# Attention and two MoE layers on one core: narrow products with one stationary operand merged, their halves added on VectorE

## The chip, the cores and the metric

One NeuronCore of a Trainium2 chip runs the whole program in one launch. The metric is the device time of that launch in microseconds (us), as the median of several executions. The engines are PE (TensorE: matmuls, with the loading of the stationary operand shown apart as PEld), DVE (VectorE), ACT (ScalarE), POOL (GpSimd) and SP (SyncE, which here only issues transfers). L842 is line 842 of the kernel before.

## The reference

```python
def mab(q, kv):                         # attention with keys = values
    s = scale * (q @ kv.transpose(0, 2, 1)); s = s - s.max(-1, keepdims=True)
    a = np.exp(s); a /= a.sum(-1, keepdims=True) + 1e-09
    return a @ kv
h = mab(I, x)                           # I: 32 inducing points, x: 2 x 11456 x 128
x = mab(x, h).reshape(22912, 128)
# layer 1: 8 experts, router by cosine with expert_emb, divided by tau
# layer 2: 8 experts, router x @ w_gate + modality_bias[modality_id]
idx = np.argmax(logits, axis=1)
gate = softmax(logits)[arange, idx]
out[mask_e] = gate[mask_e, None] * (np.maximum(x[mask_e] @ w1[e], 0.0) @ w2[e])    # w1: 128 x 1024, w2: 1024 x 128
```

Both layers choose one expert for each of the 22912 tokens.

## The kernel before

A first stage reads x, turns it, and computes the attention of the inducing points, and prepares the weights. It stores x, turned and split in two float16 halves (high and low), in HBM. The main stage then takes the 22912 tokens in 46 chunks of 500 (4 groups `j` of 125). It is a software pipeline: step `c` works on layer 2 of chunk `c`, the second router of chunk `c+1`, layer 1 of chunk `c+2`, the attention output and first router of chunk `c+3`, and the attention scores of chunk `c+4`. `all_steps` writes steps -4 to -1 and 42 to 45 out, and steps 0 to 41 are 42 turns of one loop. In the stretches shown here each chunk needs one expert for each layer, so a step has 16 **units** of work, 0 to 7 of layer 2 and 8 to 15 of layer 1.

A unit is one block of 128 of the 1024 hidden features. It goes through three engines:

- PE, `up`: the product into one of four PSUM banks (`ups[u % 4]`): three matmuls of 500 columns in layer 2 (L1278), one in layer 1 (L1268).
- ACT, L574: relu, written as the float16 high part `hhi`. DVE, L842: the low part `hlo`, from the bank and `hhi`. It then raises `lo_done`.
- PE, `down`: three matmuls of 500 columns that use `hhi` and `hlo` (L1255).

PE issues `up` of units 0 to 3, then for each unit k: wait for `lo_done` of unit k, `down` of k, `up` of k+4, and then the tasks that are hung on unit k. For the last two units (14 and 15) the wait is already for the last `hlo`, that of unit 15 (L1218).

The small work of the other chunks is a table of tasks by unit on every engine, each run behind that unit's own instruction. On PE: the first router after unit 1, the second router `second_router` after 2, `scores` after 7, `counts` after 8, the turning of the result after 12. On DVE (it works strictly in that order): `second_logits` after 4, `norm` after 5, `first_logits` and `differences` after 6, `ranks` after 7, `score_max` after 9, `score_diff` and `present` after 10, `largest` after 11, `make_flags` after 12, the loading of the flags after 14. On ACT: the exponentials of the scores (`exps`) after 13.

Three small products on PE matter here. All keep their stationary operand (the tokens, 125 or 128 columns of the array) and move something narrow past it:

- `scores` (L1326): for each group j, high x times high H, high x times low H, low x times high H, all added in the same 32 columns of the PSUM bank `SM`: 12 products of 32 columns.
- `second_router` (L1314): the same with y and the 2 x 8 columns of `wg16`: 12 products of 8 columns.
- `counts` (L1336): a column of ones times the one-hot choice of 125 tokens (16 columns), 4 products added in `TB`. `present` (L1011) makes of it the flags by which all engines later find the expert.

DVE reads their results: `second_logits` (L919, which waits for `logits_done`), `score_max` (L1000), `score_diff` (L1005) and `present` (L1011). Every DVE instruction that uses the result of the one before waits for a semaphore that this one raises (`seen`, L895).

## Time and profile before

| | |
|---|---|
| time, median of 3 runs | 1113.78 us (1111.64 to 1118.79) |
| the profiled execution's own time | 1112.48 us |
| its span in the trace | 1110.7 us |
| PE busy | 997.2 us, 90% of the span |
| DVE busy | 764.1 us, 69% |
| ACT busy | 679.1 us, 61% |
| POOL busy | 245.9 us, 22% |
| mean granted clock of PE | 0.96 of full speed |
| first stage, until about | 200 us |
| the 42 turns of the loop | from 217.5 to 1026.4 us |

Busy time of matmuls counts their whole latency, so neighbouring ones overlap: for PE the start times say more than the busy time. In a row of the timeline, the first number is the start, the second the time from the first start to the last end of the instructions merged in it. An instruction of DVE is often shown to start before the one in front of it has ended (by 0.08 to 0.09 us) where it doesn't need its result. The time in brackets at a row's end is idle time ahead of it, with what ended it.

### The profile page before, as it was taken

The numbers are of one execution on the slowest core, as the hardware profiler recorded it, in microseconds if no ns is written. First come the engines' busy times: TensorE is split into PE (matmuls) and PEld (weight loads), VectorE is DVE, ScalarE is ACT, GpSimd is POOL, SyncE is SP. The second block draws the span as 40 slices with busy tenths as digits, with TensorE's granted clock in tenths as the row PEclk, the third lists the DMA queues.
The fourth block names the chain that finished last, engine by engine and source line by source line (L and its number), as shares of the span: only waits on it lengthen the run. The fifth ranks groups of instructions, "written<-read, shape, count | busy, mean of one in ns | idle before, by whom it ended". The sixth has DMA issues, their size and how long they took to land.

```text
span 1110.7 us, 28227 instructions
## 1 busy us (share of the span) xinstructions
PE 997.2 (90%) x6551; PEld 509.5 (46%) x6551; DVE 764.1 (69%) x2224; ACT 679.1 (61%) x1660; POOL 245.9 (22%) x461
## 2 busy tenths in 40 slices
PE   5556484799999999999999999999999999999896
PEld 4344231354545544454554454554555455444342
DVE  3555485577777867677777867777776867777562
ACT  3433173476666666676666667676666666676553
POOL 2759911111111111111111111111111111111000
PEclk9888596999999999999999999999999999999998
DMA  9999371001010101101000100101010100100000
GB/s 197 307 295 295 129 236 40 13 20 33 23 28 28 28 28 28 28 19 31 24 28 28 28 28 24 32 19 30 26 28 28 28 28 20 35 19 22 20 12 20
DMA packets 50140, 64.69 MB, mean 58 GB/s; under 512 B 8346, under 2 KB 36546, under 8 KB 50094
## 3 DMA queue, kind: packets, MB, share of 16 engines
q1 hardware_dynamic: 50094, 64.11, 20.3%
q8 instruction: 25, 0.41, 0.2%
q14 instruction: 21, 0.17, 0.1%
HBM read 40.55 MB, written 23.55 MB: 58 GB/s over the span
## 4 chain that ended last, share of the span: by engine, by line
PE 82%; DMA 8%; POOL 4%; issue 3%; DVE 2%; ACT 1%; SPq 1%; ACTq 0%; POOLq 0%; DVEq 0%
PE y L1255 43%; PE up L1278 22%; PE up L1268 7%; DMA GW<-in_x 3%; DMA wraw<-in_moe_w 2%; PE y L1342 2%; POOL wraw L452 1%; PE TB L1302 1%; DMA x_turned<-GW 1%; PE SM L1326 1%; POOL W1B L456 1%; PE SM L1314 1%; PE up L1194 1%; PE TB L1290 1%; PE TB L1336 1%
## 5 line engine op out<-in xcount | busy, mean ns | idle before, releaser
L842 DVE SCALAR_TENSOR_TENSOR hlo<-up,hhi 128x500 f16<-128x500 f32 x736 | 490.5, 672 | 203.9 <-ACT hhi L574 201.1
L574 ACT ACTIVATE hhi<-up 128x500 f16<-128x500 f32 x736 | 415.7, 585 | 143.6 <-PE up L1268 77.1
L1278 PE MATMUL up<-ytb,W1B 128*128 (+1 forms) x1104 | 274.5, 378 | 18.4 <-issue 16.0
L1255 PE MATMUL y<-hhi,W2A 128*128 128x500 f16 x736 | 217.5, 377 | 1.1 <-DVE hlo L842 1.1
L1255 PE MATMUL y<-hhi,GW 128*128 128x500 f16 x736 | 216.0, 374 | 0.4 <-DVE hlo L842 0.4
L1278 PEld LDWEIGHTS up<-ytb,W1B 128*128 x1104 | 108.0, 98 | 154.6 <-issue 45.4
L1268 PE MATMUL up<-E4T,GW 128*128 (+1 forms) x368 | 138.7, 380 | 0.0
L1255 PE MATMUL y<-hlo,W2A 128*128 128x500 f16 x368 | 138.2, 376 | 0.0
L1255 PE MATMUL y<-hlo,GW 128*128 128x500 f16 x368 | 137.5, 374 | 0.0
L494 POOL TENSOR_TENSOR st<-ss,root 125x4 f32<-125x4 f32 x46 | 46.8, 1018 | 371.7 <-ACT TB L606 371.7
L467 POOL CAST E<-ex 125x256 f16<-125x256 f32 x46 | 18.2, 396 | 363.5 <-ACT ex L621 363.5
L1255 PEld LDWEIGHTS y<-hhi,W2A 128*128 x736 | 67.9, 97 | 67.2 <-issue 16.1
L1255 PEld LDWEIGHTS y<-hhi,GW 128*128 x736 | 64.8, 97 | 65.5 <-issue 20.9
L629 ACT ACTIVATE yout<-y,coef 125x128 f32<-125x128 f32 x184 | 52.6, 369 | 33.6 <-PE y L1342 33.6
L606 ACT ACTIVATE TB<-TB 125x128 f32<-125x128 f32 x184 | 48.7, 265 | 28.8 <-PE TB L1302 28.8
L702 DVE SCALAR_TENSOR_TENSOR GW<-up,GW 128x500 f16<-128x500 f32 x46 | 29.5, 675 | 44.7 <-ACT GW L512 44.6
L599 ACT ACTIVATE E4T<-TB 128x500 f16 (+1 forms) x46 | 27.0, 587 | 51.8 <-PE TB L1290 51.8
L1115 PE MATMUL up<-ident,GW 125*128 125x125 f32 x184 | 28.8, 304 | 31.9 <-DMA GW<-in_x 30.3
L1268 PEld LDWEIGHTS up<-E4T,GW 128*128 x368 | 36.0, 98 | 42.2 <-issue 1.6
L512 ACT ACTIVATE GW<-up 128x500 f16<-128x500 f32 x46 | 25.3, 588 | 47.3 <-PE up L1115 43.5
L1255 PEld LDWEIGHTS y<-hlo,GW 128*128 x368 | 35.6, 97 | 37.4 <-issue 0.3
L1255 PEld LDWEIGHTS y<-hlo,W2A 128*128 x368 | 35.9, 98 | 35.1 <-issue 0.8
(168 smaller groups left out, 1103.4 us busy)
## 6 DMA issues: line engine op xcount, KB each, us to landing
wraw<-in_moe_w SPq DMA_DIRECT2D x24, 512.0 KB, 4.3
xth<-x_turned SPq DMA_DIRECT2D x46, 250.0 KB, 2.6
out<-yout SPq DMA_DIRECT2D x46, 250.0 KB
x_turned<-GW SPq DMA_DIRECT2D x10, 1000.0 KB, 13.8
GW<-in_x SPq DMA_DIRECT2D x10, 960.0 KB
W1B<-in_moe_w SPq DMA_DIRECT2D x8, 512.0 KB, 11.6
x_turned<-GW SPq DMA_DIRECT2D x2, 750.0 KB, 9.8
GW<-in_x SPq DMA_DIRECT2D x2, 720.0 KB
```

Source lines behind the costliest of these rows:

```text
L494: nc.gpsimd.tensor_tensor(st[:, 2, :], ss[:, :], root[0:TQ, :], ALU.pow).then_inc(s["norm_ready"], 1)
L512: nc.scalar.activation(xT[:, slot, 0:CT], ups[g % 3][:, 0:CT], ACT.Copy, scale=S_X).then_inc(s["hi_ready"], 1)
L574: nc.scalar.activation(hhi[:, (u % UP) * CT:(u % UP + 1) * CT], ups[u % UP][:, 0:CT], ACT.Relu).then_inc(s["hi_done"], 1)
L599: nc.scalar.activation(E4T[:, bass.ds(parity(p) * CW, CT)].rearrange("k (j q) -> k j q", q=TQ), TB16[:, 0:TJ * (TQ + 1)].rearrange("k (j q ...
L606: ins = nc.scalar.activation(TB[0:TQ, j * C:(j + 1) * C], TB[0:TQ, j * C:(j + 1) * C], ACT.Square, accum_out=ss[:, j:j + 1])
L629: ins = nc.scalar.activation(yout[:, j * C:(j + 1) * C], y2[0:TQ, j * C:(j + 1) * C], ACT.Copy, scale=coef[:, bass.ds(parity(c) * TJ + j, 1)])
L702: nc.vector.scalar_tensor_tensor(xT[:, slot, CT:2 * CT], ups[g % 3][:, 0:CT], S_X, xT[:, slot, 0:CT], ALU.mult, ALU.subtract).then_inc(s[" ...
L842: nc.vector.scalar_tensor_tensor(hlo[:, o:o + CT], ups[u % UP][:, 0:CT], 0.0, hhi[:, o:o + CT], ALU.max, ALU.subtract).then_inc(s["lo_done ...
L1115: ins = nc.tensor.transpose(ups[g % 3][:, j * TQ:(j + 1) * TQ], xr[0:TQ, q % XR_N, k, j * C:(j + 1) * C], ident[0:TQ, 0:TQ])
L1255: ins = mm(y[:, 0:CT], W[:, bass.ds(woff + (fb * 2 * C + o), C)], h[:, k * CT:(k + 1) * CT], start=opens and fb == 0 and n == 0, stop=fb = ...
L1268: return mm(ups[k][:, 0:CT], G[:, bass.ds(goff + fb * P, P)], E4T[:, bass.ds(eoff, CT)], start=True, stop=True)
L1278: ins = mm(ups[k][:, 0:CT], W1B[:, bass.ds(woff + (wl * F + fb * P), P)], ytb[:, bass.ds(yoff + yl * CW, CT)], start=n == 0, stop=n == 2)
```

## The change

`scores`: for each j the high x now meets both halves of H in one product of 64 columns (the high and the low half of H lie side by side now, `HT16` is laid out `[P, NB, 2, M]`), and the low x meets the high half in a product of 32 columns that is added to the first half of the 64. That makes 8 products where there were 12, and 64 columns in PSUM for each j where there were 32. `second_router`: the same, 8 products (16 and 8 columns) where there were 12. `counts`: one product of 64 columns where there were 4 of 16; the four groups stay apart in PSUM.

VectorE adds what PE added before, by three instructions more in each step: `second_logits` first reduces 125 x 64 of PSUM to the 125 x 32 of `lgs`; `score_max` first reduces 125 x 256 of PSUM to the 125 x 128 of `scs` (the maximum and the difference then read `scs` in SBUF); `present` first reduces 1 x 64 of PSUM to the 1 x 16 of `cnt`. Each is a `tensor_reduce` with add, and the next instruction waits for its result. The positions in `SM` move (`S1`, `S2`), and the counts of semaphore steps in a chunk become 12 and 3.

```diff
-        HT16 = sb("HT16", [P, 2, NB * M], f16)
+        HT16 = sb("HT16", [P, NB, 2, M], f16)
-        CJ, CF, CG = 11, 2, 5
+        CJ, CF, CG = 12, 3, 5
+        S1, S2 = 2 * TJ * M, 2 * TJ * M + TJ * NE
...
-                    lg = SM[0:TQ, 160:160 + TJ * NE].rearrange("q (j e) -> q j e", e=NE)
-                    tell(nc.vector.scalar_tensor_tensor(u[:, 0, :, :], lg, 1.0 / (S_Y1 * S_G),
+                    lg = SM[0:TQ, S2:S2 + 2 * TJ * NE].rearrange("q (j h e) -> q j e h", e=NE, h=2)
+                    tell(nc.vector.tensor_reduce(lgs[:, :, :], lg, X, ALU.add), "router_steps")
+                    seen("router_steps")
+                    tell(nc.vector.scalar_tensor_tensor(u[:, 0, :, :], lgs[:, :, :], 1.0 / (S_Y1 * S_G),
...
                 def score_max():
-                    sc = SM[0:TQ, 0:TJ * M].rearrange("q (j m) -> q j m", m=M)
+                    sc = SM[0:TQ, 0:2 * TJ * M].rearrange("q (j h m) -> q j m h", h=2, m=M)
                     v.wait_ge(s["chunk_scores"], q + 1)
-                    nc.vector.tensor_reduce(mx[:, :], sc, X, ALU.max).then_inc(s["chunk_max"], 1)
+                    nc.vector.tensor_reduce(scs[:, :, :], sc, X, ALU.add).then_inc(s["chunk_sums"], 1)
+                    v.wait_ge(s["chunk_sums"], q + 1)
+                    nc.vector.tensor_reduce(mx[:, :], scs[:, :, :], X, ALU.max).then_inc(s["chunk_max"], 1)
...
                 def present():
                     v.wait_ge(s["counts_done"], J + 1)
+                    tell(nc.vector.tensor_reduce(
+                        cnt[:, :, :], TB[0:1, 0:2 * TJ * NE].rearrange("a (l j e) -> a l e j", l=2, j=TJ), X,
+                        ALU.add), "flag_steps")
+                    seen("flag_steps")
...
                     for j in range(TJ):
-                        o = 160 + j * NE
-                        for n, (yl, wl) in enumerate(((0, 0), (0, 1), (1, 0))):
-                            ins = mm(SM[:, o:o + NE], ytb[:, bass.ds(yo + (yl * CW + j * TQ), P)],
-                                     wg16[:, wl * NE:(wl + 1) * NE], start=n == 0, stop=n == 2)
+                        o = S2 + j * 2 * NE
+                        for yl, width in ((0, 2 * NE), (1, NE)):
+                            ins = mm(SM[:, o:o + width], ytb[:, bass.ds(yo + (yl * CW + j * TQ), P)], wg16[:, 0:width],
+                                     start=yl == 0, stop=yl == 1)
...
                     for j in range(TJ):
-                        for n, (xl, hl) in enumerate(((0, 0), (0, 1), (1, 0))):
+                        for xl, width in ((0, 2 * M), (1, M)):
                             o = xl * CT + j * TQ
-                            ins = mm(SM[:, j * M:(j + 1) * M], xth[:, o:o + P],
-                                     HT16[:, hl, :][:, bass.ds(bounded(pe, b * M, (NB - 1) * M), M)], start=n == 0,
-                                     stop=n == 2)
+                            ins = mm(SM[:, j * 2 * M:j * 2 * M + width], xth[:, o:o + P],
+                                     HT16f[:, bass.ds(bounded(pe, b * (2 * M), (NB - 1) * 2 * M), width)],
+                                     start=xl == 0, stop=xl == 1)
...
-                    for j in range(TJ):
-                        ins = mm(TB[0:1, 0:2 * NE], ones16[0:TQ, :], oneh[:, :, j, :], start=j == 0, stop=j == TJ - 1)
+                    ins = mm(TB[0:1, 0:2 * TJ * NE], ones16[0:TQ, :], oneh[:, :, :, :].rearrange("q l j e -> q (l j e)"),
+                             start=True, stop=True)
```

On PE, in the loop's body, from the end of the scores to the counts (`SM<-HT,xth` are the scores, `y<-` the `down` of unit 8, `up<-` the `up` of unit 12, `TB<-oneh,ones` the counts). Before:

```order
L1326 MATMUL SM<-HT,xth 128x32
L1326 ISA
L1326 MATMUL SM<-HT,xth 128x32 x11
L1218 REGISTER_ALU
L1255 ISA
L1255 MATMUL y<-hhi,W2A 128x500
L1255 ISA
L1255 MATMUL y<-hhi,W2A 128x500
L1255 MATMUL y<-hlo,W2A 128x500
L1268 ISA
L1268 MATMUL up<-E4T,GW 128x500
L1336 MATMUL TB<-oneh,ones 1x16 x4
```

Of the change, with the last pair of the four in the scores:

```order
L1339 MATMUL SM<-HT,xth 128x64
L1339 MATMUL SM<-HT,xth 128x32
L1231 REGISTER_ALU
L1268 ISA
L1268 MATMUL y<-hhi,W2A 128x500
L1268 ISA
L1268 MATMUL y<-hhi,W2A 128x500
L1268 MATMUL y<-hlo,W2A 128x500
L1281 ISA
L1281 MATMUL up<-E4T,GW 128x500
L1348 MATMUL TB<-oneh,ones 1x64
```

No instruction has changed its place there; twelve score products have become four pairs, and the four of the counts have become one.

On DVE, behind `hlo` of unit 4, the logits of the second router (`u` and `LG` are the scaled logits and the logits with the bias). Before:

```order
L842 SCALAR_TENSOR_TENSOR hlo<-up,hhi 128x500 [waits hi_done]
L919 ISA [waits gate_steps,logits_done]
L919 SCALAR_TENSOR_TENSOR u<-SM,c 125x32
L895 REGISTER_ALU [waits bias_ready]
L925 TENSOR_TENSOR LG<-u,bt 125x32 [waits router_steps]
L840 REGISTER_ALU
L842 SCALAR_TENSOR_TENSOR hlo<-up,hhi 128x500 [waits hi_done]
```

Of the change:

```order
L847 SCALAR_TENSOR_TENSOR hlo<-up,hhi 128x500 [waits hi_done]
L924 TENSOR_REDUCE lgs<-SM 125x32 [waits gate_steps,logits_done]
L900 REGISTER_ALU
L926 ISA [waits router_steps]
L926 SCALAR_TENSOR_TENSOR u<-lgs,c 125x32
L900 REGISTER_ALU [waits bias_ready]
L932 TENSOR_TENSOR LG<-u,bt 125x32 [waits router_steps]
L845 REGISTER_ALU
L847 SCALAR_TENSOR_TENSOR hlo<-up,hhi 128x500 [waits hi_done]
```

The wait for the router's products now stands on the reduction, and the register instruction that works out the place of `c1` waits for the reduction's result.

On DVE, behind `hlo` of unit 9, the maximum and difference of the scores and the flags. Before:

```order
L842 SCALAR_TENSOR_TENSOR hlo<-up,hhi 128x500 [waits hi_done]
L1000 TENSOR_REDUCE mx<-SM 125x4 [waits chunk_scores]
L840 REGISTER_ALU
L842 SCALAR_TENSOR_TENSOR hlo<-up,hhi 128x500 [waits hi_done]
L1005 TENSOR_TENSOR dd<-SM,mx 125x128 [waits chunk_max]
L1011 SCALAR_TENSOR_TENSOR fl<-TB,numbers 1x32 [waits counts_done]
L840 REGISTER_ALU
L842 SCALAR_TENSOR_TENSOR hlo<-up,hhi 128x500 [waits hi_done]
```

Of the change:

```order
L847 SCALAR_TENSOR_TENSOR hlo<-up,hhi 128x500 [waits hi_done]
L1007 TENSOR_REDUCE scs<-SM 125x128 [waits chunk_scores]
L1009 TENSOR_REDUCE mx<-scs 125x4 [waits chunk_sums]
L845 REGISTER_ALU
L847 SCALAR_TENSOR_TENSOR hlo<-up,hhi 128x500 [waits hi_done]
L1013 TENSOR_TENSOR dd<-scs,mx 125x128 [waits chunk_max]
L1019 TENSOR_REDUCE cnt<-TB 1x16 [waits counts_done]
L900 ISA
L1023 SCALAR_TENSOR_TENSOR fl<-cnt,numbers 1x32 [waits flag_steps]
L845 REGISTER_ALU
L847 SCALAR_TENSOR_TENSOR hlo<-up,hhi 128x500 [waits hi_done]
```

Two reductions have come in, ahead of `hlo` of units 10 and 11, each with a wait of the next instruction for it.

## Rows read from the trace of the kernel before

**Rows 1.** The page, part 1: busy us (share of the span) xinstructions.

```profile
PE 997.2 (90%) x6551; PEld 509.5 (46%) x6551; DVE 764.1 (69%) x2224; ACT 679.1 (61%) x1660; POOL 245.9 (22%) x461
```

**Rows 2.** Chain that ended last: start us, us, what; the loop's first turn and last.

```profile
217.53 2.70 PE up L1278 x12
...
1007.22 2.70 PE up L1278 x12
```

**Rows 3.** Timeline of PE in the loop, units 3 to 11, with the small products.

```profile
609.73 0.44 PE L1314 MATMUL SM<-wg,ytb 128*128 128x8 f16 x12
610.03 0.58 PE L1255 MATMUL y<-hhi,GW 128*128 128x500 f16 x2
...
612.98 0.58 PE L1255 MATMUL y<-hhi,GW 128*128 128x500 f16 x2
...
613.61 0.37 PE L1268 MATMUL up<-E4T,GW 128*128 x1
613.95 0.59 PE L1255 MATMUL y<-hhi,GW 128*128 128x500 f16 x2
...
614.80 0.46 PE L1326 MATMUL SM<-HT,xth 128*128 x12
615.25 0.59 PE L1255 MATMUL y<-hhi,W2A 128*128 128x500 f16 x2
...
616.20 0.25 PE L1336 MATMUL TB<-oneh,ones 125*1 125x16 f16 x4
...
618.07 0.58 PE L1255 MATMUL y<-hhi,W2A 128*128 128x500 f16 x2
```

**Rows 4.** Timeline of DVE in the same turn, from the second router's logits on.

```profile
610.33 0.19 DVE L919 SCALAR_TENSOR_TENSOR u<-SM,c 125x32 f32<-125x32 f32 x1 [0.39 <-PE SM L1314]
...
612.74 0.22 DVE L950 TENSOR_REDUCE mx<-LG 125x8 f32<-125x64 f32 x1
613.00 0.23 DVE L952 TENSOR_TENSOR ld<-LG,mx 125x64 f32<-125x64 f32 x1
613.14 0.67 DVE L842 SCALAR_TENSOR_TENSOR hlo<-up,hhi 128x500 f16<-128x500 f32 x1
...
614.45 1.26 DVE L842 SCALAR_TENSOR_TENSOR hlo<-up,hhi 128x500 f16<-128x500 f32 x2
615.62 0.28 DVE L1000 TENSOR_REDUCE mx<-SM 125x4 f32<-125x128 f32 x1
615.82 0.67 DVE L842 SCALAR_TENSOR_TENSOR hlo<-up,hhi 128x500 f16<-128x500 f32 x1
...
616.69 0.66 DVE L842 SCALAR_TENSOR_TENSOR hlo<-up,hhi 128x500 f16<-128x500 f32 x1
...
618.17 1.40 DVE L842 SCALAR_TENSOR_TENSOR hlo<-up,hhi 128x500 f16<-128x500 f32 x2
619.74 0.68 DVE L842 SCALAR_TENSOR_TENSOR hlo<-up,hhi 128x500 f16<-128x500 f32 x1 [0.16 <-ACT hhi L574]
```

**Rows 5.** Timeline of PE at the end of that turn and the start of the next.

```profile
621.67 0.37 PE L1255 MATMUL y<-hlo,W2A 128*128 128x500 f16 x1
622.11 0.59 PE L1278 MATMUL up<-ytb,W1B 128*128 x2
```

**Rows 6.** Line L919 at 610 us: DVEq is DVE's sequencer; duration ns min/median/max, starts.

```profile
L919 DVEq FUSED_REGOPS  x1: 71/71/71, 610.2 to 610.2; - x1
```

**Rows 7.** Groups of DVE by shape, 200 us to the end: busy us, mean ns, idle before.

```profile
L842 DVE SCALAR_TENSOR_TENSOR hlo<-up,hhi 128x500 f16<-128x500 f32 x728 | 485.2, 672 | 202.5 <-ACT hhi L574 199.7
...
L904 DVE TENSOR_REDUCE st<-ex 125x4 f32<-125x128 f32 x44 | 10.3, 235 | 0.0
...
L1018 DVE TENSOR_REDUCE fmax<-fl 1x4 f32<-1x32 f32 x46 | 7.5, 164 | 0.0
```

**Rows 8.** The same view, before 205 us.

```profile
L721 DVE TENSOR_REDUCE up<-y 128x1 f32<-128x501 f32 x6 | 4.1, 682 | 0.3
L783 DVE TENSOR_REDUCE mT<-SM 2x32 f32<-2x128 f32 x1 | 0.3, 279 | 0.0
```

More of the change, by code:

```diff
@@ L149, in attention_two_moe_kernel @@
         mx = sb("mx", [TQ, TJ])
+        scs = sb("scs", [TQ, TJ, M])
         dd = sb("dd", [TQ, TJ, M])
@@ L155, in attention_two_moe_kernel @@
         u = sb("u", [TQ, 2, TJ, NE])
+        lgs = sb("lgs", [TQ, TJ, NE])
+        cnt = sb("cnt", [1, 2, NE])
         LG = sb("LG", [TQ, 2, TJ, NE])
@@ L194, in attention_two_moe_kernel @@
             "up_done hi_done lo_done pass_done ranks_spread input_kept masked "
-            "chunk_loaded chunk_scores chunk_max chunk_dif chunk_exp "
+            "chunk_loaded chunk_scores chunk_sums chunk_max chunk_dif chunk_exp "
             "e4_hi_ready e4_ready e4_transposed e4t_ready "
@@ L807, in _ @@
             assert n[0] == D_HT
-            nc.vector.tensor_copy(HT16[:, 0, :], HT[:, :]).then_inc(s["ht16_ready"], 1)
+            HTb = HT[:, :].rearrange("c (b m) -> c b m", m=M)
+            nc.vector.tensor_copy(HT16[:, :, 0, :], HTb).then_inc(s["ht16_ready"], 1)
             v.wait_ge(s["ht16_ready"], 1)
-            nc.vector.tensor_tensor(HT16[:, 1, :], HT[:, :], HT16[:, 0, :], ALU.subtract).then_inc(s["ht16_ready"], 1)
+            nc.vector.tensor_tensor(HT16[:, :, 1, :], HTb, HT16[:, :, 0, :], ALU.subtract).then_inc(s["ht16_ready"], 1)
             for k in range(NB + 4 * NE):
@@ L942, in first_logits @@
                     tell(nc.vector.tensor_tensor(LG[:, 0, :, :],
-                                                 SM[0:TQ, 128:128 + TJ * NE].rearrange("q (j e) -> q j e", e=NE),
+                                                 SM[0:TQ, S1:S1 + TJ * NE].rearrange("q (j e) -> q j e", e=NE),
                                                  st[:, 5, :].unsqueeze(2).to_broadcast([TQ, TJ, NE]), ALU.mult),
@@ L997, in score_max @@
                 def score_max():
-                    sc = SM[0:TQ, 0:TJ * M].rearrange("q (j m) -> q j m", m=M)
+                    sc = SM[0:TQ, 0:2 * TJ * M].rearrange("q (j h m) -> q j m h", h=2, m=M)
                     v.wait_ge(s["chunk_scores"], q + 1)
-                    nc.vector.tensor_reduce(mx[:, :], sc, X, ALU.max).then_inc(s["chunk_max"], 1)
+                    nc.vector.tensor_reduce(scs[:, :, :], sc, X, ALU.add).then_inc(s["chunk_sums"], 1)
+                    v.wait_ge(s["chunk_sums"], q + 1)
+                    nc.vector.tensor_reduce(mx[:, :], scs[:, :, :], X, ALU.max).then_inc(s["chunk_max"], 1)
                 def score_diff():
-                    sc = SM[0:TQ, 0:TJ * M].rearrange("q (j m) -> q j m", m=M)
                     v.wait_ge(s["chunk_max"], q + 1)
-                    nc.vector.tensor_tensor(dd[:, :, :], sc, mx[:, :].unsqueeze(2).to_broadcast([TQ, TJ, M]),
+                    nc.vector.tensor_tensor(dd[:, :, :], scs[:, :, :], mx[:, :].unsqueeze(2).to_broadcast([TQ, TJ, M]),
                                             ALU.subtract).then_inc(s["chunk_dif"], 1)
@@ L1035, in dve_step @@
                     3: when(l1 or l2, factors) + when(rx, inverse),
-                    4: when(ry, second_logits) + when(joint and not ry, lambda: skip(2)),
+                    4: when(ry, second_logits) + when(joint and not ry, lambda: skip(3)),
                     5: when(rx, norm) + when(joint and not rx, lambda: skip(4)),
@@ L1203, in _ @@
             H4f = H4[:, :, :].rearrange("k b c -> k (b c)")
+            HT16f = HT16[:, :, :, :].rearrange("c b h m -> c (b h m)")
             def load_flags(c):
@@ L1299, in first_router @@
                         w = E4T[:, bass.ds(eo + j * TQ, P)]
-                        lg = mm(SM[:, 128 + j * NE:128 + (j + 1) * NE], w, H4f[:, bass.ds(b * (C + NE) + C, NE)],
+                        lg = mm(SM[:, S1 + j * NE:S1 + (j + 1) * NE], w, H4f[:, bass.ds(b * (C + NE) + C, NE)],
                                 start=True, stop=True)
```

2 lines of the change are left out of this document (1 added, 1 removed).

## The prediction

> **What bounds the kernel now.** The page comes first: PE is busy 90% of the span, DVE 69% [rows 1]. That looks like a kernel in which PE is short and DVE has room, but it is an average. The chain of waits says how the time is made up: `up` of unit 0 starts at 217.53 us in the loop's first turn and at 1007.22 us in its last, so a turn takes (1007.22 - 217.53) / 41 = 19.26 us, 42 times, and 42 x 19.26 = 809 us of the 1110.7 [rows 2]. Whatever the change does to one turn counts 42 times.
>
> So one turn is read in the timelines. On PE a matmul of 500 columns follows the one before by 0.21 us (612.98 to 613.61 for three). `down` of unit 7 should therefore start at 613.61 + 0.21 = 613.82 us; it starts at 613.95 [rows 3]. On DVE `hlo` of unit 7 ends at 613.14 + 0.67 = 613.81 us [rows 4]: PE waited for it, and starts a `down` 0.14 us after the `hlo` it waits for. The same at unit 8: `hlo` ends at 614.45 + 0.67 = 615.12 us (two of them follow each other by 1.26 - 0.67 = 0.59 us), `down` starts at 615.25, though the scores in front of it were through at about 614.80 + 12 x 0.025 = 615.10 [rows 3, 4]. PE is busy, and is held by DVE all the same.
>
> Why is DVE late there? It waited for the second router's products until 610.33 us [rows 4], and from then on it runs with nothing between its instructions until after `hlo` of unit 13. Only the last two are held by others: units 13 and 14 are shown as one row from 618.17 us, and unit 15 starts at 619.74, where three in a row would have put it at 618.17 + 2 x 0.59 = 619.35. DVE has **0.39 us of slack** in the whole stretch from 610.33 us to the turn's end [rows 4]. Its other idle time (part of the 202.5 us before `hlo`, [rows 7]) lies ahead of 610 us and helps nobody here.
>
> The end of the turn then hangs on that last `hlo`. It ends at 619.74 + 0.68 = 620.42 us; PE's wait for it stands before `down` of unit 14. The next turn starts at 622.11 us, 1.69 us after this `hlo`, while the last matmul of the turn started at 621.67, so the array was free at 621.88 [rows 4, 5]. PE's instruction stream has to pass the wait, the register work of two units and the loop's branches before `up` of unit 0, and it did not start on them before the wait let it. I read this as: next turn = end of the last `hlo` + 1.69 us.
>
> **The change, part by part.** What PE saves. From the first router product to the next `down` 0.30 us pass (609.73 to 610.03), 0.025 for each of the 12, and the row's 0.44 leave 0.44 - 11 x 0.025 = 0.165 for the latency of the last [rows 3]. 16 columns need less than 0.025 us (0.21 x 16/500), so 4 fewer save 0.10 us. Scores: 12 in 0.46 us, the same pace; 64 columns need 0.21 x 64/500 = 0.027 us, so 4 x 0.027 + 4 x 0.025 stand against 0.30, a saving of 0.09. Counts: 4 in 0.25 us, again 0.025 apart, become one, about 0.07. Together 0.26 us of a turn, 11 us of the run, if nothing but PE counted. It can't be more: nothing else is taken away.
>
> What DVE pays. First the price of a reduction. From PSUM, 128 elements take 0.28 us (L1000), 501 take 0.682: 0.0011 us an element [rows 4, 8]. It makes no difference there that 32 results are written with a stride between the elements instead of 4 without (0.279, [rows 8]). So 256 elements take 0.28 + 128 x 0.0011 = 0.42, 64 take 0.22 (as L950 in SBUF, [rows 4]), and 64 elements of one partition 0.164 + 32 x 0.0011 = 0.20 [rows 7]. An instruction that needs the result in front of it starts 0.04 us after its end (612.74 + 0.22 to 613.00, [rows 4]).
>
> - `second_logits`: the last router product ends at 609.73 + 0.44 = 610.17 us, and `u` starts at 610.33, 0.16 later, of which 0.12 is the register instruction that starts at 610.2 [rows 3, 4, 6]. In the change the reduction can start 0.04 after the products and runs 0.22; then 0.04 of wait, and the same 0.12 of the register instruction, since it now waits for the reduction: 0.42 instead of 0.16. The router is 0.10 earlier. DVE is **0.16 us later** from here on.
> - `score_max`: now 0.42 + 0.04 + the maximum of 125 x 128 in SBUF. That one is between 0.235 (L904, SBUF, [rows 7]) and 0.28 (L1000, [rows 4]); I take 0.26. `hlo` of unit 10 starts 0.20 after L1000 [rows 4], 0.08 before its end. So 0.42 + 0.04 + 0.26 - 0.08 - 0.20 = **0.44 us**.
> - `present`: 0.20 + 0.04 = **0.24 us**. The difference reads SBUF in place of PSUM; I count nothing for that.
>
> Sum on DVE: 0.16 + 0.44 + 0.24 = 0.84 us. 0.39 of it goes into the slack, and 0.45 us push the last `hlo`, and with it the next turn. In the change the path runs router, DVE from there to the end, next turn: PE's saving on scores and counts is off it, and that on the router is already in the 0.16. Does the slack stay whole? `up` of unit 15 also moves, since `hlo` of unit 11 comes 0.84 later. It now ends at 616.69 + 0.66 = 617.35 us and `down` of unit 11 starts at 618.07, so with the 0.14 between them it has 0.58 us to spare [rows 3, 4]. That `down` and the `up` of unit 15 behind it move by 0.84 - 0.58 = 0.26 us, and the last `hlo` could start 0.26 later than now, which is less than 0.45. So DVE's own row decides.
>
> 42 turns x 0.45 = 18.9 us. The steps outside the loop are few, four of them lack one or the other task, and their PE saving is as small; I count nothing for them. The profiled execution took 1112.48 us, 1.3 us below the median of the runs shown (1113.78), so 1112.48 + 18.9 = 1131.4, and I say 1131.
>
> Bounds. With 0.235 for the maximum and 0.39 for the reduction of 256 (shorter than the slope says), the push is 0.39: 1129. If a reduction with many results pays for each write as for each read (no row shows 128 results; L783 with 32 speaks against it), `scs` takes 0.42 + 0.13 and `lgs` 0.22 + 0.03: a push of 0.61, 1138. From below: if both reductions on 125 partitions hid half of their time, the push is about 0.2, 1121.
>
> The Trainium skill (VectorE: DVE Perf Modes, The TRN2 errata) gives (120 + elements) cycles from PSUM and (58 + elements) from SBUF, at 0.96 GHz. By it the reductions take 0.39, 0.19 and 0.19 us and the maximum 0.19, the sum is 0.70 and the time 1112.5 + 42 x 0.31 = 1125.5, an estimate. The trace doesn't agree for small ones: 64 elements in SBUF take 0.22 [rows 4], where it gives 0.13. The same page (Rules for kernel authors) advises to keep the count of VectorE's operations small; this change raises it by three.
>
> **The rivals.** (1) *Forecast, 0.66:* DVE's chain from the second router on sets the turn, push 0.30 to 0.58, 1125 to 1137. For it: the waits at units 7 and 8, and the gapless row. (2) *The reductions are cheap, 0.16:* they overlap with their neighbours, or cost less than the slope, and the push is 0 to 0.30: 1112 to 1125, likeliest 1121. Against it: each has its next instruction waiting for it. (3) *The other side, 0.06: PE's saving gets through.* One mechanism: the added 0.84 us stays below the slack of 0.39 us, that is, more than half of it is not on DVE's path, and then `up` of unit 15 comes earlier by the router's 0.10 and the counts' 0.07, and the turn shrinks by 0.17: 1112.5 - 7 = 1105. It decides below 0.39. For it: DVE is only 69% busy [rows 1]; against it: where the slack lies. (4) *Dear reductions, 0.12:* writes are paid too, or the later `hlo` hold ACT and PE up more than counted, 1137 to 1145.
>
> **How the numbers follow.** Predicted is the likeliest, 1131. Left out may be 2 in 10: below 1119 lie (3) and a part of (2), above 1141 a part of (4). What this kernel's measurement can tell from no change is about 1%, 11 us, that is a push of 0.27 us. Faster by over 1% would need more than the whole 0.26 us of PE: 0.02. Slower by over 1%: (1), (4) and none of the rest but its edge, 0.78. The rest, 0.20, is (2) and (3).
>
> **What would show it.** Right: a turn of 19.7 us in the chain; `u` starts 0.76 us after the first router product, not 0.60; no idle time ahead of the last two `hlo` on DVE, whose idle time before `hlo` shrinks by under 0.4 us a turn only; a gap on PE ahead of `down` of unit 11, and the next turn 1.69 us after the last `hlo`; PE's rows of scores, router and counts shorter by the 0.09, 0.10 and 0.07 us. Wrong: a turn below 19.4 us; or idle time on DVE still ahead of unit 15 while the turn is longer, which would put the cause on PE or ACT; or durations of the reductions away from 0.42, 0.22 and 0.20. The likeliest error is the tail: if PE's stream could pass the branches early, the turn would start 0.2 us sooner and the push shrink to about 0.25.

## The result and the profile after

| | before | after |
|---|---|---|
| time, median (lowest to highest) | 1113.34 us (1111.64 to 1118.79), 4 runs | 1140.53 us (1139.45 to 1146.78), 4 runs |
| ratio, 95% interval | | 1.0247 (1.0196 to 1.0299) |
| the profiled execution's own time | 1112.48 us | 1139.45 us |
| span in the trace | 1110.7 us | 1137.5 us |
| a turn of the loop | 19.26 us | 19.75 us |

The change makes the kernel 27 us slower. Forecast was 1131 us with a range of 1119 to 1141. Of the executions behind the numbers below, one of e4 took 1706.96 us at a mean granted clock of 0.56 and is left out of its median.

The page of the changed kernel, part 1 (busy us, share of the span, instructions). PE has 512 instructions fewer than in [rows 1] and DVE 140 more; the shares hardly move.

```profile
PE 1005.0 (88%) x6039; PEld 499.6 (44%) x6039; DVE 795.4 (70%) x2364; ACT 674.8 (59%) x1660; POOL 246.0 (22%) x461
```

The chain of the changed kernel that ended last, with the first and the last `up` of unit 0 in the loop (start us, us, what), against [rows 2]: (1032.98 - 223.22) / 41 = 19.75 us.

```profile
223.22 2.70 PE up L1291 x12
...
1032.98 2.70 PE up L1291 x12
```

Groups of DVE by shape in the changed kernel, 200 us to the end (busy us, mean ns | idle before), against [rows 7]:

```profile
L847 DVE SCALAR_TENSOR_TENSOR hlo<-up,hhi 128x500 f16<-128x500 f32 x732 | 482.5, 671 | 191.5 <-ACT hhi L578 191.5
L1007 DVE TENSOR_REDUCE scs<-SM 125x128 f32<-125x256 f32 x43 | 17.8, 415 | 0.0
L1009 DVE TENSOR_REDUCE mx<-scs 125x4 f32<-125x128 f32 x43 | 12.3, 286 | 1.5
...
L924 DVE TENSOR_REDUCE lgs<-SM 125x32 f32<-125x64 f32 x46 | 10.3, 225 | 10.1 <-PE SM L1327 10.1
L1019 DVE TENSOR_REDUCE cnt<-TB 1x16 f32<-1x64 f32 x46 | 9.5, 206 | 1.5 <-PE TB L1348 1.3
```

The timeline of DVE in a turn of the changed kernel (start us, time from the first start to the last end, idle time ahead in brackets), against [rows 4]:

```profile
625.53 0.23 DVE L924 TENSOR_REDUCE lgs<-SM 125x32 f32<-125x64 f32 x1 [0.17 <-PE SM L1327]
625.91 0.19 DVE L926 SCALAR_TENSOR_TENSOR u<-lgs,c 125x32 f32<-125x32 f32 x1 [0.16 <-DVE lgs L924]
...
631.19 0.41 DVE L1007 TENSOR_REDUCE scs<-SM 125x128 f32<-125x256 f32 x1
631.64 0.29 DVE L1009 TENSOR_REDUCE mx<-scs 125x4 f32<-125x128 f32 x1
631.84 0.67 DVE L847 SCALAR_TENSOR_TENSOR hlo<-up,hhi 128x500 f16<-128x500 f32 x1
...
632.62 0.20 DVE L1019 TENSOR_REDUCE cnt<-TB 1x16 f32<-1x64 f32 x1
632.86 0.18 DVE L1023 SCALAR_TENSOR_TENSOR fl<-cnt,numbers 1x32 f32<-1x32 f32 x1
...
634.45 1.89 DVE L847 SCALAR_TENSOR_TENSOR hlo<-up,hhi 128x500 f16<-128x500 f32 x3
```

The last row is the point: the last three `hlo` are one row of 1.89 us, where [rows 4] has a pair and then unit 15 with 0.16 us of idle time ahead. Back to back they would take 2 x 0.59 + 0.67 = 1.85 us, so 0.04 us of idle time are left in the row, and the slack is used up but for that.

A turn starts with `up` of unit 0; times in a turn are counted from there. That start on PE in the turn of [rows 3, 4] before:

```profile
602.85 2.70 PE L1278 MATMUL up<-ytb,W1B 128*128 x12
```

The timeline of PE in the turn of the changed kernel: its start, the `down` of units 7 and 8 (the scores between them), the counts, the `down` of units 9 and 11, and the turn's end, against [rows 3, 5]:

```profile
618.27 2.70 PE L1291 MATMUL up<-ytb,W1B 128*128 x12
...
629.52 0.59 PE L1268 MATMUL y<-hhi,GW 128*128 128x500 f16 x2 [0.22 <-DVE hlo L847]
...
630.37 0.37 PE L1339 MATMUL SM<-HT,xth 128*128 x8
630.82 0.59 PE L1268 MATMUL y<-hhi,W2A 128*128 128x500 f16 x2
...
631.77 0.19 PE L1348 MATMUL TB<-oneh,ones 125*1 125x64 f16 x1
631.89 0.59 PE L1268 MATMUL y<-hhi,W2A 128*128 128x500 f16 x2
...
633.38 0.37 PE L1281 MATMUL up<-E4T,GW 128*128 x1
633.79 0.59 PE L1268 MATMUL y<-hhi,W2A 128*128 128x500 f16 x2
...
637.55 0.37 PE L1268 MATMUL y<-hlo,W2A 128*128 128x500 f16 x1
638.01 1.23 PE L1291 MATMUL up<-ytb,W1B 128*128 x5
```

The scores take 0.37 us instead of 0.46, and `down` of unit 8 comes no sooner for it. Ahead of `down` of unit 11 PE now stands still for 633.79 - 633.38 - 0.21 = 0.20 us. The last `hlo` ends at 634.45 + 1.89 = 636.34 us, and the next turn starts 1.67 us later, at 638.01.

### The profile page after: what moved, and what is told of

It reads as the page before. It is cut to its first block, busy times and chain, and to the rows that moved or that the text cites. A ratio compares the mean times of both kernels' runs of the same rounds, so it can differ in the third digit from the quotient of the medians.

```text
span 1137.5 us, 27385 instructions
## 1 busy us (share of the span) xinstructions
PE 1005.0 (88%) x6039; PEld 499.6 (44%) x6039; DVE 795.4 (70%) x2364; ACT 674.8 (59%) x1660; POOL 246.0 (22%) x461
## 4 chain that ended last, share of the span: by engine, by line
PE 71%; DMA 7%; issue 7%; DVE 7%; POOL 4%; ACT 3%; SPq 1%; DVEq 0%; ACTq 0%; POOLq 0%
PE y L1268 36%; PE up L1291 21%; PE up L1281 4%; DMA GW<-in_x 4%; DVE hlo L847 3%; ACT hhi L578 2%; DMA wraw<-in_moe_w 2%; PE y L1355 2%; POOL wraw L456 1%; PE TB L1315 1%; DMA x_turned<-GW 1%; POOL W1B L460 1%; PE TB L1303 1%; PE up L1206 1%; DVE mx L957 1%
## 5 line engine op out<-in xcount | busy, mean ns | idle before, releaser
L847 DVE SCALAR_TENSOR_TENSOR hlo<-up,hhi 128x500 f16<-128x500 f32 x736 | 485.2, 671 | 191.7 <-ACT hhi L578 191.7
L578 ACT ACTIVATE hhi<-up 128x500 f16<-128x500 f32 x736 | 410.8, 585 | 152.8 <-PE up L1281 90.9
L598 ACT ACTIVATE ytb<-y 128x500 f32 (+1 forms) x46 | 27.0, 587 | 43.7 <-PE y L1268 43.7
```

What stands on the lines that cost most here:

```text
L578: nc.scalar.activation(hhi[:, (u % UP) * CT:(u % UP + 1) * CT], ups[u % UP][:, 0:CT], ACT.Relu).then_inc(s["hi_done"], 1)
L598: nc.scalar.activation(ytb[:, bass.ds(parity(t) * 2 * CW, CT)], y1[:, 0:CT], ACT.Copy, scale=S_Y).then_inc(s["yhi_ready"], 1)
L847: nc.vector.scalar_tensor_tensor(hlo[:, o:o + CT], ups[u % UP][:, 0:CT], 0.0, hhi[:, o:o + CT], ALU.max, ALU.subtract).then_inc(s["lo_done ...
```

## The experiments

Each is the kernel before with the edit that is shown, unless it says otherwise. "Turn" is the median distance of the loop's turns in the profiled execution. From the second turn on, the turns of one kernel agree within 0.03 us; the first is longer, by 0.03 us in the changed kernel's first profile, 0.13 before and 1.4 to 3.0 in the twelve other profiles (why, see e12). The medians of the kernel before, on the same chip as each group, were 1114.18 (e1 to e4), 1116.31 (e5 to e8) and 1115.55 us (e9 to e12).

| | turn | less 19.26 | median us | ratio, 95% interval |
|---|---|---|---|---|
| e1 router merged | 19.42 | +0.16 | 1115.83 | 1.0004 (0.9979 to 1.0029) |
| e2 scores merged | 19.55 | +0.29 | 1122.3 | 1.0082 (1.0054 to 1.0109) |
| e3 counts merged | 19.20 | -0.06 | 1106.97 | 0.9934 (0.9913 to 0.9955) |
| e4 change, additions left out | 19.08 | -0.18 | 1113.2 | 0.9976 (0.9949 to 1.0002) |
| e5 dose late | 19.43 | +0.17 | 1123.45, one run | |
| e6 dose early | 19.45 | +0.19 | 1122.23, one run | |
| e7 tasks earlier | 18.98 | -0.28 | 1108.77 | 0.9928 (0.9897 to 0.9959) |
| e8 wait later | 19.03 | -0.23 | 1101.74 | 0.9859 (0.9826 to 0.9892) |
| e9 = e7 + e8 | 18.79 | -0.47 | 1096.91 | 0.9831 (0.9799 to 0.9863) |
| e10 change + e7 + e8 | 20.05 | +0.79 | 1149.58 | 1.0303 (1.0269 to 1.0337) |
| e11 counts merged + e7 + e8 | 19.18 | -0.08 | 1107.77 | 0.9926 (0.9900 to 0.9952) |
| e12 change again | 19.73 | +0.47 | 1141.6 | 1.0228 (1.0197 to 1.0259) |

### The three parts apart: e1, e2, e3

e1 takes over only the router's part of the change:

```diff
-                        for n, (yl, wl) in enumerate(((0, 0), (0, 1), (1, 0))):
+                        for yl, width in ((0, 2 * NE), (1, NE)):
...
+                    tell(nc.vector.tensor_reduce(lgs[:, :, :], lg, X, ALU.add), "router_steps")
+                    seen("router_steps")
```

> Only the second router is merged (8 products for 12, with its reduction on VectorE); scores and counts are as before. Theory A (the turn is the later of two paths: PE's, which waits for hlo of units 7 and 8, and VectorE's, which has 0.39 us of slack before the last hlo): VectorE is 0.17 us later from the router on, units 7 and 8 have no slack, so PE and with it the up of unit 15 move by 0.17: a turn of 19.26 + 0.17 = 19.43 us, about 7 us in all. Theory B (every microsecond added to VectorE costs the turn the same share, 0.49 of 0.87 us as in the full change): 19.26 + 0.10 = 19.35. Theory C (PE's saving counts, VectorE is hidden): 19.16.

Measured: a turn of 19.42 us. The reduction and its wait cost DVE 0.16 us (by that much `hlo` of unit 7 starts later in the turn), and all of it lengthens the turn, though 0.39 us of slack lie at the turn's end. The slack lies behind the last `up`. The added work sits ahead of units 7 and 8, where PE waits for DVE (`down` of unit 7 starts 613.95 - 602.85 = 11.10 us after the turn's start before, 629.52 - 618.27 = 11.25 in the changed kernel), so it delays the last `up` as well.

e2 takes over only the scores' part:

```diff
-                        for n, (xl, hl) in enumerate(((0, 0), (0, 1), (1, 0))):
+                        for xl, width in ((0, 2 * M), (1, M)):
...
+                    nc.vector.tensor_reduce(scs[:, :, :], sc, X, ALU.add).then_inc(s["chunk_sums"], 1)
+                    v.wait_ge(s["chunk_sums"], q + 1)
```

> Only the scores are merged (8 products for 12, scs is reduced on VectorE); router and counts as before. Theory A: 0.45 us more on VectorE after unit 9, where only the slack of 0.39 and the 0.58 to 0.60 us of units 10 and 11 are touched: a turn of 19.26 + 0.06 = 19.32 us, 3 us in all. Theory B: 19.26 + 0.25 = 19.51, 11 us. Theory C: 19.17.

Measured: 19.55 us, far from the 19.32 of the theory of the slack. The timeline of e2 shows why (DVE and POOL at the flags):

```profile
627.14 0.40 POOL L468 CAST E<-ex 125x256 f16<-125x256 f32 x1 [7.48 <-ACT ex L622]
627.17 0.38 DVE L1026 CAST flags<-fmax 1x2 int32<-1x2 f32 x1
```

A conversion of two numbers takes DVE 0.38 us. In the kernel before it takes 0.146 us in the same place of the loop. It ends 0.01 us after POOL's `CAST`, as if held until POOL was through. The groups of DVE by shape, 200 us to 1020 us, say that it is so throughout e2 (mean 371 ns; the kernel before has 146 ns there, the changed one 152):

```profile
L1026 DVE CAST flags<-fmax 1x2 int32<-1x2 f32 x42 | 15.6, 371 | 0.0
```

With it the sum closes: 0.45 for the scores + 0.23 for the held conversion - 0.39 of slack = 0.29 us. It closes this well because two small terms cancel: the last `hlo` starts 0.33 us later, not 0.29 (here it waits for ACT, as in the changed kernel; see the part on the prediction), and the next turn follows it 0.04 us sooner (1.65 us, not 1.69). The Trainium skill (SBUF — State Buffer, Who interferes with whom) says that VectorE and GpSimd share a pair of ports as an exclusive lock, that a `cast` of VectorE can ask for it, and that the one that comes second waits for the whole instruction of the other; it says that `tensor_reduce` never does. The trace agrees on the conversion. On the reductions e2 shows nothing, since none of them runs beside POOL there; in the changed kernel `lgs` begins beside a 1.02 us instruction of POOL in every turn and takes 225 ns, so it isn't held.

e3 takes over only the counts' part:

```diff
-                    for j in range(TJ):
-                        ins = mm(TB[0:1, 0:2 * NE], ones16[0:TQ, :], oneh[:, :, j, :], start=j == 0, stop=j == TJ - 1)
+                    ins = mm(TB[0:1, 0:2 * TJ * NE], ones16[0:TQ, :], oneh[:, :, :, :].rearrange("q l j e -> q (l j e)"),
+                             start=True, stop=True)
...
+                    tell(nc.vector.tensor_reduce(
+                        cnt[:, :, :], TB[0:1, 0:2 * TJ * NE].rearrange("a (l j e) -> a l e j", l=2, j=TJ), X,
+                        ALU.add), "flag_steps")
```

> Only the counts are merged (1 product for 4, cnt is reduced on VectorE). Theory A: 0.25 us more on VectorE is under the slack of 0.39, PE saves 0.06 behind unit 8 on the path to the up of unit 15: a turn of 19.20 us, 2 to 3 us less in all. Theory B: 19.26 + 0.14 = 19.40, 6 us more. Theory C: 19.20.

Measured: 19.20 us, so this part alone makes the loop 42 x 0.06 = 2.5 us shorter (the rest of its 7 us lies outside the loop, see e12). Its 0.25 us on DVE come behind unit 10, fit into the slack of 0.39, and PE's 0.06 us get through. The three parts apart give +0.16 + 0.29 - 0.06 = 0.39 us, together 0.49: they share one slack, and of e1 to e3 and the change only e2 has the held conversion.

### The additions left out: e4

The changed kernel without the three reductions: DVE reads the first of the halves or groups, so the low half of the router's and scores' products and three of the four groups of the counts are computed and not used. (So that the first group lies in front, the product of the counts takes its columns in another order.)

```diff
-                    nc.vector.tensor_reduce(scs[:, :, :], sc, X, ALU.add).then_inc(s["chunk_sums"], 1)
-                    v.wait_ge(s["chunk_sums"], q + 1)
-                    nc.vector.tensor_reduce(mx[:, :], scs[:, :, :], X, ALU.max).then_inc(s["chunk_max"], 1)
+                    nc.vector.tensor_reduce(mx[:, :], sc[:, :, :, 0], X, ALU.max).then_inc(s["chunk_max"], 1)
```

> All three products merged as in the change, but VectorE adds nothing: it reads the first half of the router's and the scores' columns and the first group's counts, with as many instructions as before (so the low parts and three of four groups are missing from the result). Theory A: without the added 0.87 us the slack is whole and PE's saving on router (0.10) and counts (0.06) gets through, that on the scores does not, since unit 8 waits for hlo: a turn of 19.10 us, 6.5 us less. If PE's saving is worth nothing anywhere: 19.26. If all of it counts: 19.01. The loop starts 5.7 us later in the full change than before; if that comes from the merged products or the place of HT16 and not from the added instructions, it shows here too, at about 223 us instead of 217.5.

Measured: 19.08 us. The cheaper products are worth 0.18 us of a turn when DVE adds nothing, not the 0.25 by which they shorten PE's rows, and the loss of the loop's turn is all in the additions: 19.75 - 19.08 = 0.67 us. The second question of the expectation is answered too: the loop begins at 218.35 us here, not at 223, so neither the merged products nor the place of `HT16` make it late.

### Where DVE has slack: e5, e6

The same useless reduction of 125 x 128 in SBUF, three times behind `hlo` of unit 13 (0.58 us), or once behind unit 4 (0.19 us):

```diff
+                def extra():
+                    for k in range(3):
+                        nc.vector.tensor_reduce(dum[:, k, :], ident[0:TQ, :].rearrange("q (j m) -> q j m", j=4), X, ALU.max)
...
+                    13: when(joint, extra),
```

> The kernel before, with three reductions of 125 x 128 (of the identity, into a scratch tile that nobody reads) more on VectorE behind hlo of unit 13, behind the flags, so that only the slack ahead of the last hlo is touched. Each occupies VectorE for about 0.20 us, 0.60 together. Theory A (0.39 us of slack there, everything above is paid in full): the turn grows by 0.60 - 0.39 = 0.21 us, to 19.47. Theory B (each microsecond costs the turn 0.49/0.87 of itself wherever it stands): +0.34, 19.60.

> The kernel before, with one such reduction (0.20 us) behind the second router's logits, after unit 4, where VectorE's gapless stretch begins and PE waits for hlo of units 7 and 8. Theory A: no slack on that path, the turn grows by the whole 0.20 us, to 19.46, though it is a third of the work of the other dose. If only the slack at the end counted: 19.26. Theory B: +0.11, 19.37.

Measured: 0.58 us late cost 0.17 us of a turn (the last `hlo` is 0.19 us later), so 0.39 us went into slack; 0.19 us early cost 0.19 us. The end of the turn in e5, DVE (the three move what follows by 624.35 - 623.77 = 0.58 us, and the last two `hlo` are one row):

```profile
623.77 0.65 DVE L1034 TENSOR_REDUCE dum<-ident 125x4 f32<-125x128 f32 x3
624.35 1.24 DVE L843 SCALAR_TENSOR_TENSOR hlo<-up,hhi 128x500 f16<-128x500 f32 x2
```

### What gates the turn's end: e7, e8, e9

e7 puts two tasks of PE one unit earlier, e8 lets PE wait for the last `hlo` only before `down` of unit 15, e9 does both:

```diff
-                         7: when(xq, scores), 8: when(joint, counts), 12: when(l2, out_transposes)}
+                         6: when(xq, scores), 7: when(joint, counts), 12: when(l2, out_transposes)}
...
-                    pe.wait_ge(s["lo_done"], base + (k + 1 if k < len(us) - 2 else len(us)))
+                    pe.wait_ge(s["lo_done"], base + (k + 1))
```

> The kernel before, with PE's tasks moved up by a unit: scores behind unit 6 in place of 7, counts behind unit 7 in place of 8. Theory A: PE waits 0.13 us for hlo of unit 7 and 0.15 for hlo of unit 8; with the scores (0.30) ahead of unit 7 and the counts (0.27) between 7 and 8 that work falls into the waits. The down of unit 8 stays where it is (VectorE's chain sets it), what came behind it is earlier by the counts' 0.27 us: a turn of 18.99 us, 11 us less in all; VectorE's slack of 0.39 covers it. If the waits at 7 and 8 are none of the turn's limits: 19.26.

> The kernel before, with PE's wait for the last hlo moved from ahead of the down of unit 14 to ahead of that of unit 15 (each down waits for its own hlo). Theory A: the next turn starts 1.69 us after the last hlo because PE's instruction stream must pass what stands behind that wait; with two register instructions (0.25 us) fewer behind it, the next turn starts at most 0.22 us earlier (then the array itself is the limit, 0.21 us after the last matmul's start): a turn of 19.04 to 19.10 us. If the time between the turns is the loop's branches alone and not the wait: 19.26.

> The kernel before with the edits of the last two runs together: PE does scores after unit 6 and counts after unit 7, and its wait for the last low part stands before the down of unit 15 instead of 14. Nothing is left out. Apart, a turn fell from 19.26 to 18.98 us and to 19.03 us. Theory (the last low part is gated by the up of unit 15 in front of it and by the distance of PE's wait behind it, two links in a row): the gains add, 19.26 - 0.28 - 0.23 = 18.75 us, and the time is about 1114 - 42 x 0.51 = 1093 us, give or take the 6 us by which the stretches outside the loop differ from kernel to kernel. Rival (both edits buy the same time twice, the array being the limit behind them): a turn of 18.95 us and 1101 us.

Measured: 0.28, 0.23 and 0.47 us off a turn, with the later edit a little short of the sum. In e8 the next turn starts 1.46 us after the last `hlo` instead of 1.69, and the last `hlo` itself stays where it was. The end of e8's turn, PE, shows what stops it there: nothing is left between the last product of 500 columns and the next turn (0.21 us), so the array is the limit.

```profile
617.53 0.37 PE L1255 MATMUL y<-hlo,W2A 128*128 128x500 f16 x1
617.74 1.22 PE L1278 MATMUL up<-ytb,W1B 128*128 x5
```

e9 is faster than both kernels of this case, 1096.91 us, with no product merged; 42 x 0.47 = 19.7 us are what its loop gives.

### The change on the faster base: e10, e11

> The change, with both edits. Nothing is left out. The theory that VectorE sets the turn of the change (all of its slack is used up) says that putting scores and counts one unit earlier on PE buys nothing here, since VectorE comes to them in its own order, and that only the wait helps: 19.75 - 0.23 = 19.52 us, against 18.75 of the kernel before with the same edits, so the change costs 0.77 us in a turn there instead of 0.49: about 1125 us. Rival (the loss lies on PE or with the late up of unit 15): both edits buy their 0.51 us, 19.24 us, 1114 us.

> Only the counts merged (one product, one reduction of 1 x 64 on VectorE), with both edits. Nothing is left out. Alone the merged counts made the turn 0.06 us shorter, because their 0.25 us on VectorE went into the slack of 0.39 us before the last low part. With scores and counts earlier that slack is 0.39 - 0.28 = 0.11 us. Theory of the slack: VectorE now pays 0.25 - 0.11 = 0.14 us, and the turn is 18.75 + 0.14 = 18.89 us, longer than without the merge. Rival (the merge of the counts is a gain of 0.06 us of PE whatever stands around it): 18.69 us.

Measured: both theories are wrong for e10. The change gets slower by the two edits, 20.05 us instead of 19.75. The timeline of e10, DVE, POOL and the last `hhi` of ACT:

```profile
619.96 0.40 POOL L471 CAST E<-ex 125x256 f16<-125x256 f32 x1 [7.37 <-ACT ex L625]
...
620.43 0.67 POOL L475 TENSOR_TENSOR E<-ex,E 125x256 f16<-125x256 f32 x1
620.52 0.60 DVE L1035 CAST flags<-fmax 1x2 int32<-1x2 f32 x1
...
621.70 0.59 ACT L578 ACTIVATE hhi<-up 128x500 f16<-128x500 f32 x1 [1.20 <-DVE flags L1036]
```

And the same place in the changed kernel:

```profile
633.97 0.40 POOL L471 CAST E<-ex 125x256 f16<-125x256 f32 x1 [7.59 <-ACT ex L625]
634.32 0.15 DVE L1035 CAST flags<-fmax 1x2 int32<-1x2 f32 x1
634.38 0.14 DVE L1036 TENSOR_TENSOR flags<-fsum,fmax 1x2 int32<-1x2 f32 x1
634.45 0.67 POOL L475 TENSOR_TENSOR E<-ex,E 125x256 f16<-125x256 f32 x1
```

In the change as it is, the conversion is shown to start 0.05 us before POOL's `CAST` ends and 0.13 us before POOL's next instruction starts, around the pause of 0.08 us between the two (634.37 to 634.45), and takes 0.15 us. In e10 PE's earlier scores and counts bring ACT's exponentials 0.22 us forward and POOL's work with them, and the conversion meets the long one and takes 0.60 us, again until POOL has ended (620.43 + 0.67 = 621.10; 620.52 + 0.60 = 621.12). That is 0.45 us. The sum: the last `hlo` comes 0.45 us later, the wait behind it gives back 1.67 - 1.52 = 0.15, net 0.30, as measured.

e11: expected 18.89 by the slack, measured 19.18. 0.14 us are the slack (0.25 - 0.11), 0.15 the same conversion, 0.30 us long behind POOL's `CAST`:

```profile
624.44 0.40 POOL L468 CAST E<-ex 125x256 f16<-125x256 f32 x1 [7.20 <-ACT ex L622]
624.55 0.30 DVE L1028 CAST flags<-fmax 1x2 int32<-1x2 f32 x1
```

The last `hlo` starts 0.33 us later in the turn than in e9, 0.04 more than these two, since with the later flags it waits for ACT, which loads them; and 0.06 more lie between the last `hlo` and the next turn, unexplained. The direction is settled: the same edit that gains 0.06 us in e3 loses 0.39 us here. A version in which the flags are not converted while POOL works was not tried.

### The change once more: e12, and what lies outside the loop

> The change as it is, once more. Nothing is left out. In its first profile the loop explains 42 x 0.49 = 20.7 us of the 27 us by which it is slower, and the other 6 us stand before the loop's first turning of a result (240.2 against 234.2 us). If the stretch before the loop goes by the kernel's code, it is at 240 us again; if it varies by execution, it lies anywhere in 234 to 241 us. The turn is 19.75 us in both cases, and the time 1140 us or down to 1134 us.

Measured: the turn is the same within 0.02 us, the loop's first turn begins at 224.08 us here (223.22 in the first profile, 217.53 in the kernel before). What an execution spends outside 41 turns can be taken from its span, if the turn of the profiled execution holds for all executions of its kernel (an assumption; what the first turn is too long falls into this number):

| outside the 41 turns, us | lowest | median | highest | executions |
|---|---|---|---|---|
| before | 317.7 | 323.4 | 330.0 | 51 |
| e1, e2, e3 | 312.9 | 318.4 | 328.2 | 29 |
| change (both sets) | 326.2 | 330.2 | 337.2 | 9 |
| e4 | 322.8 | 329.2 | 330.6 | 9 |
| e7 | 323.5 | 328.8 | 331.5 | 7 |
| e8 | 315.8 | 319.7 | 320.3 | 4 |
| e9 | 322.6 | 324.8 | 326.1 | 4 |
| e10 | 323.1 | 325.4 | 326.9 | 4 |
| e11 | 316.1 | 319.4 | 320.8 | 6 |

So it varies by some 10 us from one execution to the next and still has a level for each kernel: about +7 us for the change, -5 us for each of its parts alone, +5 and -4 us for e7 and e8, whose medians and ratios in the table above have to be read with that. With both edits the change is only 2 us above the kernel before (e10). The loop's turn is the cleaner measure.

Part of the spread is the clock of TensorE. The first profile of the change and e12 are the same kernel; the stretch from the start of the loop's last turn to the end, in the first and in e12 (us, busy us of PE, PEld, DVE, ACT and POOL with instructions, granted clock, share and GB/s of the DMA):

```profile
1033.00:1137.50 104.50, 82.82 (x424) 38.14 (x424) 57.17 (x168) 51.40 (x116) 6.25 (x19) 0.95 0.06 17
1035.80:1146.00 110.20, 87.31 (x424) 39.36 (x424) 57.49 (x168) 51.40 (x116) 6.25 (x19) 0.90 0.06 16
```

The same work takes 5.7 us longer at a mean clock of 0.90. The first turn of the loop takes 22.72 us at 0.87 in e12, and 19.78 at 1.00 in the first profile: 2.9 us more. Together that is 8.6 of the 9.5 us between the two. (In all twelve profiles with a first turn 1.4 to 3.0 us too long, the clock in it is 0.87 to 0.93.) From the third turn to the last the clock is at its full 2.4 GHz in every profile; outside, parts of the time are at the lower level of 1.2 GHz. Behind the loop of e12 it falls five times, the last time at the very end; the other four falls begin inside a stretch without work of the kind that is shown next, or up to 1.2 us behind one (in e12 these begin at 1055.46, 1079.73, 1104.52 and 1121.50 us). Over all executions the median of the mean clock is 0.955 before, 0.950 and 0.951 in e7 and e4 (+5 and +6 us), 0.959 in e8 (-4), so these levels go with the clock. That of the change (0.957 and 0.955) doesn't.

Another part can be seen in the chain, which has stretches of PE of about 3 us in which it waited for nothing that the profile shows, between steps that are written out. The changed kernel after the loop:

```profile
1052.66 3.29 issue
...
1075.15 2.94 issue
...
1098.07 2.66 issue
...
1113.22 3.97 issue
```

And e1, whose last two steps go without a long one:

```profile
1035.27 3.21 issue
...
1059.35 2.78 issue
...
1081.78 2.53 PE up L1282 x12
...
1094.10 0.92 issue
```

All such stretches over 1.5 us, two ahead of the loop included, sum to 19.0 us before, 21.2 in the change (21.8 in e12), 13.4, 14.4 and 13.1 in e1 to e3. That carries the 5 us of the parts alone and 2 of the 7 us of the change. What sets their number was not settled. It isn't the work: e1 to e3 do more on DVE than the kernel before and have fewer.

And a part stands in the first stage. Of the 6.7 us by which the first profile of the change has more outside its 41 turns than the profile before, 4.2 have passed when the first product that the change touches starts. Those scores ahead of the loop, before and in the change:

```profile
170.85 0.47 PE L1326 MATMUL SM<-HT,xth 128*128 128x32 f16 x12 [1.48 <-DVE GW L818]
175.05 0.38 PE L1339 MATMUL SM<-HT,xth 128*128 128x64 f16 x8 [1.47 <-DVE GW L823]
```

They start at 175.71 us in e12, but at 171.05 in e4, which has the same merged products and layout, and at 174.09 in e9, which merges nothing. So neither a merged product nor an addition makes this part. Whether it belongs to the kernel or to the execution is open, with one trace of most kernels.

## Why the prediction was right, and where it was not

**The direction and most of the size.** 1140.5 us lies in the range, 0.5 us from its edge; 1131 was forecast. Of the 27 us, the loop carries 42 x 0.49 = 20.7, where 18.9 was forecast. The other 6.5 lie outside it, and that they did not leave the range was luck: the nine executions of the change go from 1137.0 to 1147.9 us, and the median of the repeat is 1141.6. By its push of 0.49 us in a turn the change is the forecast, rival (1), 0.30 to 0.58. By its time it stands among the numbers of rival (4), 1137 to 1145, whose mechanism did not occur: `scs` took 0.415 us, where paid writes would have made it 0.55.

**What bounds the kernel.** The reading of units 7 and 8 and of the slack held. e6 shows that nothing is free ahead of them, e5 measures the slack as 0.39 us, the number read from [rows 4]. e8 shows that the wait before `down` of unit 14 and PE's stream behind it are what the turn hangs on; the step named as the likeliest error, a stream that passes the branches early, did not occur: 1.67 us after, 1.69 before.

**The price on DVE.** `scs` 415 ns (0.42 taken), `lgs` 225 (0.22), `cnt` 206 (0.20). The maximum in SBUF took 286 ns, more than the 0.26 taken and above both bounds, which were 0.235 and 0.28: this maximum of 125 x 128 was no cheaper in SBUF than in PSUM, and L904, which I took as its lower bound, is a reduction of another tile. From the starts: `u` 0.77 us after the first router product (0.76 forecast), and `hlo` of units 7, 10 and 13 start 0.16, 0.61 and 0.87 us later in the turn than before (medians of the turns). That is 0.16 for the router, 0.45 for the scores and 0.26 for the counts, where 0.16, 0.44 and 0.24 were forecast: 0.87 instead of 0.84. The turn grew by 0.49 instead of 0.45.

By the formula of the Trainium skill (VectorE: DVE Perf Modes, The TRN2 errata) the push was 0.31; its 0.39 us for 256 elements of PSUM is near, its 0.19, 0.19 and 0.19 for the small ones are all under the 225, 206 and 286 ns of the rows above.

**What PE saves.** Router 0.10 and scores 0.09 as worked out (first to last start 0.18 instead of 0.28 us, and 0.19 instead of 0.28). Counts 0.06, not 0.07. e4 is the rival in which PE's saving gets through, made true: 0.18 us, where 0.17 was said for it. That rival failed for the reason given, the 0.87 us stand in DVE's path; e3 is the case under the slack, and there it holds.

**"DVE's own row decides" was only half right.** I took `up` of unit 15 as the other thing that the last `hlo` waits for, and found 0.26 us (measured 0.30). Between the two stands a third that I left out: ACT's sequencer loads the flags, which DVE now writes later, ahead of `hhi` of unit 15 (line L572 of the changed kernel in that turn, duration ns, start us):

```profile
L572 ACTq TENSOR_LOAD <-flags x1: 310/310/310, 634.6 to 634.6; - x1
```

`hhi` of unit 15 starts at 635.05 us, 16.78 into the turn; its `up` starts at 16.16, and before `hhi` followed it by 0.41, which would have been 16.57. `hhi` ends at 17.37, `hlo` starts at 17.40, and DVE alone would have come to 17.36. So the two nearly tie: ACT's path decides by 0.04 us, and that is what the omission cost the forecast; in e10, where the flags are later, ACT idles 1.20 us ahead of the same `hhi`.

**"I count nothing for the steps outside the loop"** is the step that failed: 6.5 of the 9.5 us by which 1131 was too low (1.8 are the loop's, the rest is the profiled execution's distance to the median). The reason given (few steps, small work) is about work, and no work explains them. What the runs show in its place is a time outside the loop that varies by some 10 us from one execution to the next, in part with the granted clock, and has levels that differ by kernel; of the 6.7 us between the two profiled executions, 4.2 stand ahead of the first product that the change touches. The cause of the change's level stays open. Nothing in the trace of before told its sign.

**A mishap that was close and not seen.** The forecast had no rival in which a small DVE instruction is held by POOL. In the changed kernel it falls around a pause of POOL of 0.08 us and isn't held; in e2, e10 and e11 it takes 0.23, 0.45 and 0.15 us longer.

## What to carry to other kernels

Products that only add up in PSUM can be the cheaper addition: here a saving of 0.25 us on PE cost 0.87 us of DVE, on the engine that the turn waits for, though PE was the one that is 90% busy. Ask of each added instruction whether it stands ahead of the last place without slack or behind it, since slack at the end of a turn doesn't pay for work at its start (e5 against e6), and it can be spent once (e3 against e11). And look first for a wait that stands too early in the order: one line (e8) took 0.23 us off a turn, nearly what all the merged products save on PE.
